# Attention work of an attention and two-expert kernel, handled in batches of two groups behind the first tile

## The edit

Behind the first tile, the attention of a tile is done in two batches of two groups. The scores of both groups of a batch go one behind the other, into both halves of the same pair of PSUM banks; the maximum, subtraction, exponential, sum, division, turning, the copy of the turned probabilities and the values cover both groups, so that DVE and ACT have half as many instructions of twice the size (128x1024). Only the copy to `stage` stays one instruction for each group. Scores lie behind blocks 2 and 14, the division at 4 and 16, the turning behind 8 and 20, the values behind 11 and 23. `expd` is twice as large and the probabilities are written in place of the exponentials. The turned probabilities lie where the batch's first queries and keys lay, so the load of that group for the next tile waits for the batch's values. The loop on SP is unrolled. The first tile still goes by single groups.

```diff
-    SPACING = 6
-    def at(offset):
-        return {SPACING * g + offset: g for g in range(GROUPS)}
-    S_AT, P_AT, O_AT = at(2), at(5), at(8)
-    NORM_AT = at(3)
+    BATCHES = GROUPS // 2
+    S_AT, NORM_AT, P_AT, O_AT = ({offset: 0, offset + 12: 1} for offset in (2, 4, 8, 11))
...
-        expd = at_room("expd", [P, PAIRS, 2, CHUNK], 48128)
-        probs = at_room("probs", [P, PAIRS, 2, CHUNK], 48640)
-        probs_T = at_room("probs_T", [P, PAIRS, 2, CHUNK], 49152)
+        expd = at_room("expd", [P, 2 * PAIRS, 2, CHUNK], 48128)
+        probs_T = [at_room(f"probs_T{b}", [P, 2 * PAIRS, 2, CHUNK], 36864 + 2048 * b) for b in range(BATCHES)]
...
+        def batch_done(tile, b):
+            return GROUPS * tile + 2 * b + 2
...
-            def load_qkv(tile, groups):
-                for g in groups:
-                    sp.wait_ge(scores_done, GROUPS * (tile - 1) + g + 1)
-                    load_qk(sp, tile, g)
-                    sp.wait_ge(attn_done, GROUPS * (tile - 1) + g + 1)
+            def load_qkv(tile, b):
+                sp.wait_ge(scores_done, batch_done(tile - 1, b))
+                load_qk(sp, tile, 2 * b + 1)
+                sp.wait_ge(attn_done, GROUPS if isinstance(tile, int) and tile == 1 else batch_done(tile - 1, b))
+                load_qk(sp, tile, 2 * b)
+                for g in range(2 * b, 2 * b + 2):
                     load_v(sp, tile, g)
...
-            with sp.Fori(1, FP + 1) as tile:
-                for g in range(GROUPS):
-                    load_qkv(tile + 1, [g])
-                    if g > 0:
-                        prepare(tile - 1, g - 1)
+            for tile in range(1, FP + 1):
+                load_qkv(tile + 1, 0)
+                prepare(tile - 1, 0)
+                prepare(tile - 1, 1)
+                load_qkv(tile + 1, 1)
+                prepare(tile - 1, 2)
                 store_y(tile - 1)
...
-            def stage_x(tile, g, src):
-                act.wait_ge(attn_done, GROUPS * tile + g + 1)
-                if g + 1 < GROUPS:
-                    act.wait_ge(shifted, GROUPS * tile + g + 2)
-                nc.scalar.activation(by_chunk(stage, g), src.rearrange("p c (a s) -> p c a s", a=PAIRS),
-                                     ACT.Copy).then_inc(x_staged, 1)
+            def stage_x(tile, b):
+                act.wait_ge(attn_done, batch_done(tile, b))
+                for h in range(2):
+                    src = (left, right)[h](ATTN_DUO).rearrange("p c (a s) -> p c a s", a=PAIRS)
+                    nc.scalar.activation(by_chunk(stage, 2 * b + h), src, ACT.Copy).then_inc(x_staged, 1)
...
+            def shift_scores(done, src, first=0, pairs=2 * PAIRS):
+                scores = src.rearrange("p c (a s) -> p a c s", a=pairs)
+                groups = pairs // PAIRS
+                dve.wait_ge(scores_done, done)
+                nc.vector.reduce_max(rowmax[:, 0:pairs, :], scores, AX.X).then_inc(max_done, groups)
+                dve.wait_ge(max_done, done)
+                wait(dve, probs_turned, done - 2)
+                nc.vector.tensor_tensor(expd[:, first:first + pairs, :, :], scores,
+                                        rowmax[:, 0:pairs, :].unsqueeze(3).to_broadcast([P, pairs, 2, CHUNK]),
+                                        ALU.subtract).then_inc(shifted, groups)
...
             def attention(tile, t):
                 if t in O_AT:
-                    attend(tile, O_AT[t], right(ATTN_DUO))
+                    b = O_AT[t]
+                    pe.wait_ge(id_ready, 1)
+                    pe.wait_ge(pT_ready, batch_done(tile, b))
+                    for h in range(2):
+                        pe.wait_ge(v_loaded[2 * b + h], 16 * (tile + 1))
+                    for h in range(2):
+                        attend(2 * b + h, (left, right)[h](ATTN_DUO), probs_T[b][:, h * PAIRS:(h + 1) * PAIRS, :, :])
                 if t in S_AT:
-                    pe.wait_ge(id_ready, 1)
-                    if S_AT[t] == 0:
-                        wait(pe, x_staged, GROUPS * (tile - 1))
-                    score(S_AT[t], left(ATTN_DUO))
+                    for h in range(2):
+                        score(2 * S_AT[t] + h, (left, right)[h](ATTN_DUO))
                 if t in P_AT:
-                    turn_probs(tile, P_AT[t], left(ATTN_DUO))
+                    turn_probs(batch_done(tile, P_AT[t]), duo_banks[ATTN_DUO][:, :, :])
...
                     if slot in S_AT and not last:
-                        pe.wait_ge(qk_loaded[S_AT[slot]], 16 * (tile + 2))
+                        for h in range(2):
+                            pe.wait_ge(qk_loaded[2 * S_AT[slot] + h], 16 * (tile + 2))
+                        wait(pe, x_staged, GROUPS * tile + 2 * S_AT[slot])
```

More of the change, by code:

```diff
@@ L114, in attention_moe_program @@
         a_ring = at_room("a_ring", [P, A_SLOTS, 2, HS], 46080, F32R)
[L116 to L119, removed]
+        rowmax = sb("rowmax", [P, 2 * PAIRS, 2])
+        rowsum = sb("rowsum", [P, 2 * PAIRS, 2])
+        rowsum_eps = sb("rowsum_eps", [P, 2 * PAIRS, 2])
+        rowinv = sb("rowinv", [P, 2 * PAIRS, 2])
         identity = sb("identity", [P, P])
@@ L252, in load_w1 @@
                 sp.dma_start(raw1(f, 0, BLK1), w1[f, :, :]).then_inc(w1_loaded[f], 16)
-            EARLY, LATE = range(GROUPS // 2), range(GROUPS // 2, GROUPS)
             W1_AHEAD = 8
@@ L259, in _ @@
                 load_w1(f)
-            load_qkv(1, EARLY)
+            load_qkv(1, 0)
             for f in range(W1_AHEAD, FB1):
                 load_w1(f)
-            load_qkv(1, LATE)
-            with sp.Fori(1, FP + 1) as tile:
-                for g in range(GROUPS):
-                    load_qkv(tile + 1, [g])
-                    if g > 0:
-                        prepare(tile - 1, g - 1)
+            load_qkv(1, 1)
+            for tile in range(1, FP + 1):
[4 more added lines that the diff above has]
+                prepare(tile - 1, 2)
                 store_y(tile - 1)
@@ L272, in _ @@
             for tile in range(FP + 1, TILES - 1):
-                load_qkv(tile + 1, range(GROUPS))
+                for b in range(BATCHES):
+                    load_qkv(tile + 1, b)
                 store_y(tile - 1)
@@ L381, in round_op, with exp_scores, copy_probs_T @@
                 nc.scalar.activation(x_op[:, j, 0, :, :], op_source(j), ACT.Copy).then_inc(op_hi_ready, 1)
[L383 to L390, removed]
-            def stage_x(tile, g, src):
-                act.wait_ge(attn_done, GROUPS * tile + g + 1)
-                if g + 1 < GROUPS:
-                    act.wait_ge(shifted, GROUPS * tile + g + 2)
-                nc.scalar.activation(by_chunk(stage, g), src.rearrange("p c (a s) -> p c a s", a=PAIRS),
-                                     ACT.Copy).then_inc(x_staged, 1)
+            def exp_scores(done, first=0, pairs=2 * PAIRS):
+                act.wait_ge(shifted, done)
+                span = expd[:, first:first + pairs, :, :]
+                nc.scalar.activation(span, span, ACT.Exp, scale=SCALE).then_inc(exp_done, pairs // PAIRS)
+            def copy_probs_T(done, dst, src, pairs=2 * PAIRS):
+                act.wait_ge(probs_turned, done)
+                nc.scalar.activation(dst[:, 0:pairs, :, :].rearrange("p (b x) e s -> p b (x e s)", b=2), src,
+                                     ACT.Copy).then_inc(pT_ready, pairs // PAIRS)
+            def stage_x(tile, b):
[3 more added lines that the diff above has]
+                    nc.scalar.activation(by_chunk(stage, 2 * b + h), src, ACT.Copy).then_inc(x_staged, 1)
             def round_x(split):
@@ L405, in attention @@
                 if t in P_AT:
-                    copy_probs_T(tile, P_AT[t], left(ATTN_DUO))
+                    copy_probs_T(batch_done(tile, P_AT[t]), probs_T[P_AT[t]], duo_banks[ATTN_DUO][:, :, :])
                 if t in O_AT:
@@ L409, in attention @@
                         act.wait_ge(y_stored, 16 * (tile - 1))
-                    stage_x(tile, O_AT[t], right(ATTN_DUO))
+                    stage_x(tile, O_AT[t])
                 if t in S_AT:
-                    exp_scores(tile, S_AT[t])
+                    exp_scores(batch_done(tile, S_AT[t]))
             def elu_exp_step(tile, f):
@@ L522, in _ @@
             for g in range(GROUPS):
-                exp_scores(0, g)
+                exp_scores(g + 1, g % 2 * PAIRS, PAIRS)
                 if g >= 1:
-                    copy_probs_T(0, g - 1, left(FIRST_DUO[g - 1]))
+                    copy_probs_T(g, probs_T[0], left(FIRST_DUO[g - 1]), PAIRS)
                     if g + 1 == GROUPS:
@@ L530, in _ @@
                         round_w1(g - 1)
-            copy_probs_T(0, GROUPS - 1, left(FIRST_DUO[GROUPS - 1]))
+            copy_probs_T(GROUPS, probs_T[0], left(FIRST_DUO[GROUPS - 1]), PAIRS)
             round_first_x(GROUPS - 1)
@@ new lines, in normalise @@
+            def normalise(done, first=0, pairs=2 * PAIRS):
+                groups, span = pairs // PAIRS, expd[:, first:first + pairs, :, :]
```

(55 more changed lines are left out.)

## The computation

```python
# q, k, v: (8 batch, 8 heads, 576 positions, 64), chunks of 64 positions, 9 chunks
scores = scale * np.matmul(q_c, k_c.transpose(0, 1, 2, 4, 3))
scores = scores - np.max(scores, axis=-1, keepdims=True)
attn = np.exp(scores)
attn = attn / (np.sum(attn, axis=-1, keepdims=True) + 1e-09)
out = np.matmul(attn, v_c)
x = out.transpose(0, 2, 1, 3).reshape(4608, 512)
# first expert: w_in (512, 2048), w_out (2048, 512)
h = x @ w_in
x = np.where(h > 0.0, h, np.exp(np.minimum(h, 0.0)) - 1.0) @ w_out
# second expert: w_gate, w_val (512, 1536), w_out (1536, 512)
gate = 1.0 / (1.0 + np.exp(-(x @ w_gate)))
out = (gate * (x @ w_val)) @ w_out
```

## The kernel as it stood

| | |
|---|---|
| median of 3 runs | 1700.73 us (1700.6 to 1700.94) |
| the profiled execution's own time | 1700.63 us |
| its span in the profile | 1698.8 us |
| PE busy | 1683.0 us, 99% |
| DVE busy | 819.2 us, 48% |
| ACT busy | 505.6 us, 30% |
| POOL busy | 306.8 us, 18% |
| granted PE clock | 1.0 of full speed |

### One profiled run, no edit

How to read it: one execution, slowest core, us unless ns; L and a number is a source line. 1 busy time by engine, 2 the same in 40 slices (tenths; PEclk the granted TensorE clock), 3 DMA queues, 4 the chain that set the end, 5 groups by cost and what they waited for, 6 DMA issues and landing times.

```text
span 1698.8 us, 26246 instructions
## 1 busy us (share of the span) xinstructions
PE 1683.0 (99%) x10248; PEld 1472.6 (87%) x10248; DVE 819.2 (48%) x1368; ACT 505.6 (30%) x885; POOL 306.8 (18%) x244
## 2 busy tenths in 40 slices
PE   7999999999999999999999999999999999999999
PEld 6888888888888888888889999999999999999998
DVE  6456555655555464544344434444434444344434
ACT  4433332333332332323331232232232224123222
POOL 4343222322223220001111021020011002102000
PEclk9999999999999999999999999999999999999999
DMA  9124333332323231001276455445446444543541
GB/s 359 32 94 155 116 120 105 119 108 101 120 99 119 97 127 36 25 0 62 87 270 244 145 197 211 162 172 218 173 145 233 173 160 183 206 172 142 199 173 37
DMA packets 42097, 241.86 MB, mean 142 GB/s; under 512 B 4032, under 2 KB 4032, under 8 KB 30656
## 3 DMA queue, kind: packets, MB, share of 16 engines
q1 hardware_dynamic: 41472, 240.14, 39.0%
q10 hardware_dynamic: 576, 1.05, 0.2%
HBM read 193.99 MB, written 47.19 MB: 142 GB/s over the span
## 4 chain that ended last, share of the span: by engine, by line
PE 98%; DVE 1%; ACT 0%; DMA 0%; issue 0%; DVEq 0%
PE banks L770 64%; PE banks L857 31%; PE banks L751 1%; PE banks L731 1%; PE banks L738 1%; DMA qk_in<-in_qk 0%; PE banks L792 0%; DVE probs L570 0%; DVE rowsum L563 0%; ACT expd L385 0%; DVE rowsum_eps L565 0%; DVE expd L557 0%; DVE rowmax L555 0%; ACT x_hi L512 0%; DVE value L621 0%
## 5 line engine op out<-in xcount | busy, mean ns | idle before, releaser
L857 PE MATMUL banks<-x_op,ring 128*128 128x384 f32 x3024 | 540.1, 336 | 0.6 <-ACT first_product L456 0.5
L857 PEld LDWEIGHTS banks<-x_op,ring 128*128 128x128 f32 x3024 | 528.5, 188 | 8.5 <-ACT first_product L456 1.1
L770 PE MATMUL banks<-act_hi,weights 128*128 128x512 f32 x1152 | 358.4, 392 | 0.0
L770 PE MATMUL banks<-x_hi,weights 128*128 128x512 f32 x1136 | 354.8, 393 | 0.7 <-DVE act L601 0.7
L770 PE MATMUL banks<-wo,a_ring 128*128 128x512 f32 x1296 | 308.0, 391 | 0.0
L770 PEld LDWEIGHTS banks<-wo,a_ring 128*128 128x128 f32 x1296 | 242.3, 188 | 48.0
L770 PEld LDWEIGHTS banks<-act_hi,weights 128*128 128x128 f32 x1152 | 213.9, 188 | 43.2
L615 DVE TENSOR_TENSOR u<-first_product,banks 128x384 f32<-128x384 f32 x144 | 79.8, 554 | 355.7 <-PE banks L857 354.5
L770 PEld LDWEIGHTS banks<-x_hi,weights 128*128 128x128 f32 x1136 | 210.0, 188 | 45.6 <-DVE act L601 0.9
L770 PE MATMUL banks<-act_lo,weights 128*128 128x512 f32 x576 | 224.6, 390 | 0.0
L770 PE MATMUL banks<-x_lo,weights 128*128 128x512 f32 x568 | 221.6, 390 | 0.0
(11 more groups left out here) (63 smaller groups left out, 1042.8 us busy)
## 6 DMA issues: line engine op xcount, KB each, us to landing
ring<-gv_scratch SPq DMA_DIRECT2D x72, 1792.0 KB, 7.3
gv_scratch<-prep_parts SPq DMA_DIRECT2D x24, 896.0 KB, 4.3
qk_in<-in_qk SPq DMA_DIRECT2D x36, 512.0 KB, 5.1
y_scratch<-stage SPq DMA_DIRECT2D x9, 1024.0 KB, 5.0
y_in<-y_scratch SPq DMA_DIRECT2D x6, 1536.0 KB, 6.8
raw<-in_w SPq DMA_DIRECT2D x16, 512.0 KB, 12.9
v_rows<-in_v SPq DMA_DIRECT2D x32, 256.0 KB, 2.7
out<-z_rows SPq DMA_DIRECT2D x5, 1536.0 KB, 11.2
```

Of the source, the lines that this page charges most:

```text
L770: last = nc.tensor.matmul(dst, stationary, moving, start=start and j == 0, stop=stop and j == 2)
L857: last = nc.tensor.matmul(dst, w_parts[:, a, :], x_parts[:, b, :], start=BEGINS[j] and k == 0 and i == 0, stop=k == KH - 1 and i == 2, ski ...
```

## Expected

PE was taken as the bound; 0.33 us for a stretch and 0.06 us for turnings a tile gave 8 x 0.39 = 3 us, 2.5 to 3 expected. Forecast 1698.0 us, range 1696.0 to 1701.5.

## Measured

The edit hardly moved the run time (-0.28%).

The changed kernel took 1695.84 us (median, 1695.58 to 1696.16), the kernel before 1700.52 us beside it: a ratio of 0.9972, 95% interval 0.9963 to 0.9982. It is 4.7 us faster, where 2.7 us had been forecast, and lies just under the range, which began at 1696.0 us. The profiled execution's span is 1693.8 us.

The account below looks back on a forecast made before the run.

Parts of the forecast that it names:

- PE is the bound and the other engines are off the path: From 40 to 1000 us PE waits 0.5 us in all; fewer, larger DVE and ACT instructions are worth nothing.
- The risk that the doubled DVE instructions hold PE up: DVE instructions growing from 0.69 to about 1.3 us idle PE 0.5 us in 16 batches: about 1706 us; slower, chance 0.10.
- The slack of some 3 us: ELU steps behind two doubled DVE instructions, about 2.5 us, still leave some 3 us before PE needs that block.
- One stretch fewer a tile, at 0.33 us: In attention, four stretches of small matmuls a tile in place of five save 0.33 us a tile.
- Entering a stretch: On PE, going from large to small matmuls costs 0.15 us: a run of 32 takes 0.62 against 0.47 us.
- Leaving: On PE, going from small to plain matmuls costs 0.18 us: 36 plain ones take 8.39 against 8.21 us.
- Two turnings joined, at 0.03 us: Turning eight transposes at once in attention saves hardly more than 0.03 us a time, 0.06 us a tile.
- The sum on record, 8 x 0.39 = 3 us: Savings on PE in attention over eight tiles come to 3 us; 2.5 to 3 us expected.
- no change beyond 0.2%: The whole kernel's outcome, at 1698.0 us, given chance 0.62 against 0.28 for faster and 0.10 for slower.

## Looking back

### Why the prediction was right on the mechanism and too small in its size

**The main cause.** The kernel went from 1700.52 to 1695.84 us (ratio 0.9972, 0.9963 to 0.9982) because PE, which is busy all through this stage, changes less often between its plain 128x512 matmuls and the short ones of attention. A tile had five stretches of small 64x64 matmuls (scores and values) and four turnings (the transposition of the probabilities, four 128x128 matmuls each), and has four stretches and two turnings of eight. One stretch fewer is worth about 0.38 us a tile and the turnings, joined two by two, about 0.18 us. With the softmax, the buffers and the loads as changed and only these numbers put back, the kernel took 1700.05 us, the time of before within its interval (ratio 0.9987 to 1.0006).

**PE is the bound and the other engines are off the path: right.** PE waited for 0.5 us from 40 to 1000 us in both kernels. With DVE and ACT again at one instruction for each group, and PE's program left alone, the time was 1695.91 us against 1695.84.

**The risk that the doubled DVE instructions hold PE up: it did not come.** DVE instructions had been put at 1.3 us. The subtraction grew from 692 to 1225 ns, and the division, now in place, from 714 to 1738 ns on average, more than forecast:

```profile
L576 DVE TENSOR_TENSOR expd<-expd,rowinv 128x1024 f32<-128x1024 f32 x16 | 27.8, 1738 | 1.7
...
L563 DVE TENSOR_TENSOR expd<-banks,rowmax 128x1024 f32<-128x1024 f32 x16 | 19.6, 1225 | 1.5
```

PE's list of waits in this stage has nothing from it. The slack of some 3 us for the steps of the ELU had been estimated without rows; the trace of the changed kernel bears it out. Here the last step of an ELU behind the doubled maximum and subtraction ends at 223.92 + 0.95 = 224.87 us, and PE first needs its result at 228.22, 3.35 us later:

```profile
223.92 0.95 DVE L608 TENSOR_TENSOR act_lo<-act,act_hi 128x512 fp32r<-128x512 f32 x1 [1.11 <-ACT act_hi L426]
...
228.22 0.39 PE L782 MATMUL banks<-act_lo,weights 128*128 128x512 f32 x1
```

Of all such pairs behind the first, at the start of the stage, the closest leaves 3.1 us (116.05 to 119.19 us); in the kernel before, the closest leaves 2.1.

**One stretch fewer a tile, at 0.33 us: the count was right, the size was not.** The price had two parts. Entering a stretch was taken as 0.15 us (0.62 us for a first run of 32 small matmuls against 0.47 us for one that follows another), and that holds. Leaving was taken as 8.39 - 8.21 = 0.18 us, the 36 plain matmuls behind a small run against the 36 behind a turning. But the 8.21 us were no plain ones: they carried the turning's own cost. The long stretch without attention, 19.72 us for 87 matmuls in the kernel before, gives 0.2267 us each and 8.16 us for 36. Leaving thus costs 0.23 us and a stretch 0.38 us. Measured by itself, with the scores of each batch in two stretches, a tile took 94.88 us in place of 94.10, 0.39 us for each of two more stretches, and the kernel 1702.32 us.

**Two turnings joined, at 0.03 us: too small, and this was the larger part of the miss.** No row gave the 0.03 us, and the 8.21 us behind a turning had been taken as plain, so that its cost did not show. A turning of four costs 0.44 us and 0.05 us in the plain matmuls behind it, 0.49 us; one of eight 0.87 and 0.02, 0.89 us. Two turned into one save 0.09 us, and that twice a tile. With only the turnings split again the kernel took 1697.18 us, 1.3 us more than the 1695.91 us of the kernel with only the softmax put back, 0.08 us for each of 16.

**The sum.** 8 x (0.38 + 2 x 0.09) = 4.5 us, against 4.6 us between the traces (94.68 us a tile before, 94.10 after) and 4.7 us between the times. The prices also fill the whole tile of 384 plain matmuls and eight runs of 32 small ones: 384 x 0.2267 + 8 x 0.47 + 5 x 0.38 + 4 x 0.49 = 94.67 us before, and with 4 x 0.38 + 2 x 0.89 in place of the last two terms 94.11 us after. Measured were 94.68 and 94.10 us, so nothing else in a tile changed by more than about 0.01 us. The sum on record, 8 x 0.39 = 3 us, missed 0.19 us a tile: 0.05 us in leaving a stretch, 2 x 0.06 = 0.12 us in the turnings, the rest rounding. That took the outcome from the forecast "no change beyond 0.2%", which was given 0.62, to 0.28% faster (interval 0.18 to 0.37%).

The kernel with the numbers of stretches and turnings put back did not return the whole gain: 4.1 of 4.8 us in the times (1700.05 us against 1695.91 and 1700.67) and 4.3 us in the traces (94.64 us a tile). The 0.04 us a tile to the 94.68 of the kernel before lie in the turnings, behind which 12 and 24 plain matmuls took 0.05 and 0.03 us over plain, where the 36 of the kernel before took 0.05. The 0.2 us between times and traces are left unexplained; the single runs of that kernel scatter by 0.7 us.

What PE does at such a change can be seen in its timeline, here of the kernel after at the values of a batch (start us, us, matmuls; L782 are the plain ones, L753 the values; the ends are modelled, the starts are what counts):

```profile
244.75 0.39 PE L782 MATMUL banks<-x_lo,weights 128*128 128x512 f32 x1
245.07 1.16 PE L753 MATMUL banks<-probs_T,v_rows 64*64 64x64 f32 x64
246.16 0.73 PE L782 MATMUL banks<-act_hi,weights 128*128 128x512 f32 x2
```

The first small matmul starts 0.32 us behind the last plain one, whose pitch is 0.23 us: 0.09 us in which nothing starts. The Trainium skill, on its page "TensorEngine Tiling (Array Packing)", section "Key Properties", says that a change of the tiling mode drains the engine. The step from 128x128 to 64x64 is such a change, and the gap of 0.09 us agrees with it. That it is the drain, and not something else that a change of shape brings, was not tried by itself, and a turning, which stays at 128x128, costs 0.02 to 0.05 us too.

### What to carry to other kernels

Where PE never waits, the same matmuls in fewer stretches are a gain by themselves: count the changes from plain to small matmuls and price each with what the trace gives for entering and for leaving (here 0.38 us together, and 0.09 us for joining two turnings of four transposes). Take the plain pitch from a long stretch with nothing special ahead of it, and not from one that stands behind another interruption. Fewer and bigger instructions on engines with idle time next to a full PE bought nothing here (1695.91 against 1695.84 us), and they cost nothing either, since behind the first block each ELU was still ready 3.1 us or more ahead of its use on PE.

### What the runs showed of the hardware that was not expected

- Leaving a run of 64x64 matmuls costs more than entering it. In the chain, whose pieces end at modelled ends, it is 0.23 us against 0.15 us; by the starts in the timeline above, 0.09 us go before the first small matmul and the rest of the 0.38 us behind it. The 0.23 us are the same whether 12, 36 or 72 plain matmuls follow (2.95, 8.39, 16.55 us) and whether the run had 32 or 64 matmuls.
- Inside such a stretch scores and values may follow each other at no cost: the values of one group and the scores of the next took 0.62 + 0.47 us before, and two groups' scores 1.09 us after.
- Behind transposes of 128x128 float32 the plain matmuls take longer too, by 0.02 to 0.05 us in all, so that four cost 0.49 us in all and eight 0.89 us.
